# Retention and two gated layers: weights of the fold ahead of the first chunk, the first batch's attention steps moved

**Profile.** How to read it: one execution, slowest core, us unless ns; L and a number is a source line. 1 busy time by engine, 2 the same in 40 slices (tenths; PEclk the granted TensorE clock), 3 DMA queues, 4 the chain that set the end, 5 groups by cost and what they waited for, 6 DMA issues and landing times.

```text
span 939.9 us, 19506 instructions
## 1 busy us (share of the span) xinstructions
PE 925.0 (98%) x7858; PEld 900.6 (96%) x7858; DVE 679.0 (72%) x945; ACT 519.1 (55%) x855; POOL 131.7 (14%) x140
## 2 busy tenths in 40 slices
PE   8989999999999998999999999999999999999998
PEld 7879999999999997999999999999999999999998
DVE  5677797687577778979687698776455454788874
ACT  4648878778778878444344445434232243455443
POOL 1635201101000640000000022720000004100000
PEclk9999999999999999999999999999999999999999
DMA  9947545645633865172512624431311125355421
GB/s 326 330 158 227 183 145 175 214 150 163 211 118 109 271 204 185 64 266 92 200 69 95 229 94 153 180 109 60 102 68 60 58 75 173 131 180 191 151 101 68
DMA packets 78793, 144.17 MB, mean 153 GB/s; under 512 B 7536, under 2 KB 47472, under 8 KB 78704
## 3 DMA queue, kind: packets, MB, share of 16 engines
q1 hardware_dynamic: 76896, 140.58, 43.8%
q10 hardware_dynamic: 1808, 2.36, 0.7%
HBM read 90.48 MB, written 52.43 MB: 152 GB/s over the span
## 4 chain that ended last, share of the span: by engine, by line
PE 89%; DVE 4%; DMA 3%; ACT 2%; issue 2%; SPq 1%; POOL 1%; ACTq 0%; DVEq 0%
PE ps L750 47%; PE ps L828 33%; PE ps L738 4%; PE ps L678 2%; PE ps L685 1%; PE ps L646 1%; DVE x_parts L1508 1%; DMA g_scratch<-g_last 1%; PE ps L653 1%; DMA out_raw<-in_w_out 1%; DVE raw L1487 1%; DMA raw_regions<-in_w_dn 0%; ACT u_buf L1012 0%; DVE weights L1380 0%; DMA raw<-g_scratch 0%
## 5 line engine op out<-in xcount | busy, mean ns | idle before, releaser
L750 PE MATMUL ps<-x_parts,weights 128*128 128x384 f32 x2688 | 474.2, 335 | 0.7 <-ACT g_buf L1023 0.5
L750 PEld LDWEIGHTS ps<-x_parts,weights 128*128 128x128 f32 x2688 | 464.8, 188 | 4.6 <-ACT g_buf L1023 1.5
L828 PE MATMUL ps<-x_parts,weights 128*128 128x384 f32 x2016 | 352.2, 335 | 4.3 <-DVE x_parts L1508 2.8
L828 PEld LDWEIGHTS ps<-x_parts,weights 128*128 128x128 f32 x2016 | 349.1, 188 | 7.1 <-issue 5.0
L1036 ACT CAST x_parts<-raw 128x768 fp32r<-128x768 f32 x168 | 139.9, 837 | 159.0 <-PE ps L828 136.6
L1508 DVE TENSOR_TENSOR x_parts<-raw,x_parts 128x768 fp32r<-128x768 f32 x168 | 162.2, 968 | 60.5 <-ACT x_parts L1036 60.1
L1093 ACT COPY p_buf<-ps 128x384 f32<-128x384 f32 x96 | 46.1, 480 | 139.9 <-PE ps L750 139.9
L1570 DVE TENSOR_TENSOR p_buf<-ps,p_buf 128x384 f32<-128x384 f32 x96 | 53.2, 554 | 84.9 <-PE ps L750 84.9
L1487 DVE TENSOR_TENSOR raw<-raw 128x768 f32<-128x768 f32 x96 | 91.8, 958 | 1.2 <-DMA raw<-g_scratch 0.4
L1302 POOL TENSOR_TENSOR raw_regions<-raw_regions 128x256 f32<-128x256 f32 x25 | 21.9, 878 | 441.7 <-DMA raw_regions<-in_w_up 202.0
L1470 DVE SCALAR_TENSOR_TENSOR g_buf<-g_buf,u_buf 128x384 f32<-128x384 f32 x96 | 60.6, 638 | 25.2 <-ACT u_buf L1014 24.6
(11 more groups left out here) (84 smaller groups left out, 635.7 us busy)
## 6 DMA issues: line engine op xcount, KB each, us to landing
raw<-g_scratch SPq DMA_DIRECT2D x64, 384.0 KB, 5.0
g_scratch<-g_buf SPq DMA_DIRECT2D x96, 192.0 KB, 2.8
keys<-in_chunks SPq DMA_DIRECT2D x24, 512.0 KB, 4.7
p_scratch<-p_buf SPq DMA_DIRECT2D x64, 192.0 KB, 1.9
raw<-p_scratch SPq DMA_DIRECT2D x32, 384.0 KB, 4.9
raw_regions<-in_w_up SPq DMA_DIRECT2D x14, 512.0 KB, 4.5
v_rows<-in_chunks SPq DMA_DIRECT2D x24, 256.0 KB, 5.1
q_cols<-in_chunks SPq DMA_DIRECT2D x24, 256.0 KB, 5.4
```

The lines of the kernel that those rows point to most:

```text
L750: last = nc.tensor.matmul(ps[:, bank, 0:TB], weights[:, region, op, w, kc * P:(kc + 1) * P], x_parts[:, slot, x, kc * TB:(kc + 1) * TB], s ...
L828: last = nc.tensor.matmul(ps[:, lo + mp, 0:TB], weights[:, region, op, w, mp * P:(mp + 1) * P], x_parts[:, slot, x, jj * TB:(jj + 1) * TB] ...
```

**Starting point.**

- median of 3 runs: 940.75 us (939.87 to 941.85)
- the profiled execution: 941.78 us, its span 939.9 us
- PE busy: 925.0 us, 98% of the span
- DVE busy: 679.0 us, 72%
- ACT busy: 519.1 us, 55%
- POOL busy: 131.7 us, 14%
- chain that ended last: PE 89%, DVE 4%, DMA 3%, ACT 2%, issue 2%
- granted TensorE clock: 1.00

**Task.**

```python
def attn(q, k, v):                      # 4 batches, 8 heads, 768 tokens, head size 64
    gamma = 1.0 - 2.0 ** (-5.0 - np.arange(H))
    for t in range(S):
        state = gamma * state + einsum('bhd,bhe->bhde', k[:, :, t], v[:, :, t])
        y[:, :, t] = D ** -0.5 * einsum('bhd,bhde->bhe', q[:, :, t], state)

x = attn(q, k, v) as (3072, 512)
h = x @ w_in                            # 512 x 2048
g = where(h >= 1, h, where(h <= -1, 0, (h + 1) ** 2 / 4))
x = g @ w_out                           # 2048 x 512
out = (((x @ w1) * (x @ w2)) @ w3) @ moe2_w_out     # w1, w2: 512x1024, w3: 1024x1024, 1024x512
```

**Change tried.** The loads of the output weight's blocks 3 to 7 and of w3's step 4 are issued ahead of the constants and of chunk 0 (values, keys, queries); the load of w3's step 5 stays behind chunk 0. `attn_scores(0)` comes after step 3 in place of 2, and the first four `attn_out` come after steps 5, 7, 9 and 11 in place of 4, 6, 8 and 10. VectorE splits w3's step 5 ahead of `attn_probs(0)`, ScalarE decays the state and casts the first x blocks one step later, and GpSimd scales the values of chunk c+2 ahead of the sums of unit c (in place of chunk c+1). The loads of chunks 3 and 4 and of units 2 and 3 are moved by a step.

```diff
--- before.py
+++ after.py
@@ -65,7 +65,7 @@
 FOLD_STEPS += [[(row, jc) for jc in range(4, J2)] for row in range(4)]
 FOLD_STEPS += [[(row, 4 * part + j) for j in range(4)] for row in range(4, J2) for part in range(2)]
 
-OUT_AT = [4, 6, 8, 10, 12, 13]
+OUT_AT = [5, 7, 9, 11, 12, 13]
 W3_SLOTS = 6
 WARM_UP = 9
 FOLD_ORDER = [(kind, n) for n in range(4) for kind in ("w3", "w_out2")]
@@ -482,18 +482,19 @@
             sp.dma_start(w3_raw[:, w3_at(0), LO, 256:512], w3_d[0, :, 256:512]).then_inc(w3_loaded[0], 16)
             for n in range(FOLD_NO["w3", 1], FOLD_NO["w3", 3] + 1):
                 load_fold(n)
+            for n in range(FOLD_NO["w3", 3] + 1, FOLD_NO["w3", 4] + 1):
+                load_fold(n)
             sp.dma_start(consts[:, :], consts_d).then_inc(consts_loaded, 16)
             load_chunk(0)
-            for n in range(FOLD_NO["w3", 3] + 1, FOLD_NO["w3", 5] + 1):
-                load_fold(n)
+            load_fold(FOLD_NO["w3", 5])
             for k in range(len(FOLD_STEPS) - W3_SLOTS):
                 load_fold(FOLD_NO["w3", k + W3_SLOTS])
                 if k == 0:
                     load_chunk(1)
-                if k in (3, 5, 7, 9):
-                    load_chunk(k // 2 + 1)
-                if k in (1, 4, 6, 8):
-                    load_unit(UP_UNIT + (1, 4, 6, 8).index(k))
+                if k in (3, 6, 8, 9):
+                    load_chunk((3, 6, 8, 9).index(k) + 2)
+                if k in (1, 4, 5, 7):
+                    load_unit(UP_UNIT + (1, 4, 5, 7).index(k))
 
             for n in range(LAST + 1):
                 b, q = divmod(n, QUADS)
@@ -875,7 +876,7 @@
                     fold_first()
                 else:
                     fold(n)
-                if n == 2:
+                if n == 3:
                     attn_scores(0)
                 if n in OUT_AT:
                     attn_out(OUT_AT.index(n))
@@ -1102,8 +1103,8 @@
             for n in range(FOLD_NO["w3", 1], FOLD_NO["w3", 5] + 1):
                 fold_piece(n)
             for k in range(len(FOLD_STEPS)):
-                if k % 2 and 0 <= k // 2 - 1 < CPB - 1:
-                    decay_state(k // 2 - 1)
+                if k % 2 == 0 and 0 <= k // 2 - 2 < CPB - 1:
+                    decay_state(k // 2 - 2)
 
                 if W3_SLOTS <= k + W3_SLOTS - 1 < len(FOLD_STEPS):
                     fold_piece(FOLD_NO["w3", k + W3_SLOTS - 1])
@@ -1114,8 +1115,8 @@
                     store_fold(ROW_DONE_AT[k])
                 if k in (5, 7, 9, 11):
                     unit_high((5, 7, 9, 11).index(k))
-                if k in (9, 11):
-                    x_high(1 if k == 9 else 2, 0)
+                if k in (10, 12):
+                    x_high(1 if k == 10 else 2, 0)
 
             act.wait_ge(zeroed, 1)
             snap(C11, 0)
@@ -1317,9 +1318,10 @@
                 nc.gpsimd.tensor_tensor(s4, a12, s2, ALU.subtract).then_inc(stage_summed, 1)
 
             attn_chunk(0)
+            attn_chunk(1)
             for c in range(CPB):
-                if c + 1 < CPB:
-                    attn_chunk(c + 1)
+                if c + 2 < CPB:
+                    attn_chunk(c + 2)
                 if c < 4:
                     unit_sums(c)
 
@@ -1585,10 +1587,9 @@
             nc.vector.memset(half[:, 1:2], 0.0)
             nc.vector.memset(probs[:, 0, :, :], 0.0).then_inc(zeroed, 1)
 
-            for n in range(FOLD_NO["w3", 4] + 1):
+            for n in range(FOLD_NO["w3", 5] + 1):
                 fold_piece(n)
             attn_probs(0)
-            fold_piece(FOLD_NO["w3", 5])
             for k in range(len(FOLD_STEPS)):
                 if k in OUT_AT:
                     done = OUT_AT.index(k)
```

**Effect.** Change in run time: +0.43%.

| | before | changed |
|---|---|---|
| median of 7 runs each, taken together | 941.85 us | 944.99 us (944.55 to 946.43) |
| ratio, 95% interval | | 1.0043 (1.0031 to 1.0056), slower |
| span of the profiled execution | 939.9 us | 943.1 us |
| PE busy | 925.0 us | 925.0 us |
| last step of the fold ends (trace) | 68.86 us | 72.29 us |

TensorE's work is the same, and the difference is there when the fold ends: 3.43 us of the 4.0 us that the ratio gives (0.0043 of 941.85). The two medians are 3.14 us apart and the two traced spans 3.2; the 4.0 us is the upper of these figures.

The account below looks back on a forecast made before the run. It took TensorE to bound the fold and the rest; 0.6 + 0.9 - 0.5 = 1.0 us gained on average, with 940.1 us given for the likeliest case, where most of the large gap stays; range 937.3 to 942.0.

Parts of the forecast that it names:

- TensorE bounds the fold: First 69 us: TensorE nearly always busy, everything after is its own chain, so what the fold saves should reach the end.
- the start: Before step 5: gaps of 1.06 us vanish, 0.5 us of new waiting for chunk 0 comes, so 0.6 us gained.
- the gap of 2.51 us inside step 13: At 57.74 us, waiting for nothing shown: 0.35 chance of vanishing or shrinking, some 0.9 us gained on average.
- a late scaling of y: Outputs 3, 4 and 5, only 2.83 us apart, with unit splits and late unit sums: 0.5 us lost.
- strongest rival: Late unit sum holds ScalarE, state decay, outputs 4 and 5 by about 3 us: 943.2 us; slower overall given 0.12.
- the likeliest case: Whole kernel: the large gap inside step 13 stays, most of it, and the time is 940.1 us.
- the large gap's share: Inside step 13: the some 0.9 us counted on average for the 2.51 us gap vanishing or shrinking.

**Why the prediction was wrong.**

**The main cause.** The changed kernel is 0.43% slower, about 4.0 us. TensorE does the same 925.0 us of work; it waits 4.17 us in two places (2.53 us at 47 us, 1.64 us at 56 us) for VectorE to scale y, the output of the chunk before. Three moves of the change make this wait together:

1. GpSimd scales the values of chunk c+2 ahead of the sums of unit c. These values are still being loaded: the load of chunk 4's was issued at 36.96 us, they were scaled from 42.47 us, and only then came the sums of unit 2, until 48.6 us, though unit 2 itself was not what GpSimd waited for.
2. The loads of chunks 3 and 4 are a step later (those of units 2 and 3 a step earlier), and so is what waits for them.
3. The outputs stand after odd steps, where VectorE's queue has the split of a unit (steps 6, 8, 10) ahead of attention's probs. Before, they stood after the same even steps, with the probs ahead of the split.

As the queues are worked in order, the late sum holds ScalarE's cast of the unit, behind it the state's decay and the next cast of w3, and then VectorE's splits of w3 and of the unit, and then probs, state and y. At the first wait the probs of chunk 3 (its masked scores) start at 47.17 us in place of 39.57; one step of that, 2.83 us, is only the later place of the outputs. Of the rest, 1.8 us is GpSimd itself: it scaled chunk 3's values in 2.80 us beside a split on VectorE, and chunk 4's in 1.04 us with none beside it.

With any one of the three taken back in the changed kernel, the ratio to before falls from 1.0043 to between 1.0013 and 1.0017, and the waits for y from 4.17 us to 0 (values one chunk ahead), 1.6 (loads put back) and 1.04 us (VectorE's unit splits a step later). Done alone in the kernel before, the values two chunks ahead cost nothing (0.9991, no wait for y), and the later outputs 1.16 us of waiting (1.0008, not clear of 1). The moved loads alone were not run.

**Steps of the prediction.**

- That TensorE bounds the fold and what the fold gains or loses reaches the end: held for this change. The fold ends 3.43 us later and the span is 3.2 us longer.
- That the start (the late weights loaded ahead of chunk 0, the first scores a step later) gives 0.6 us: the direction held and the size was low. The trace shows 0.98 us, since no new waiting came: the values were scaled from 14.72 us, not 15.5, and the keys and queries, for which the prediction had only a latest time, were there when step 3 ended. In the four traces with the new start and the later outputs, step 6 began at 25.46 to 25.90 us; less a step of 2.83 us, that is 1.0 to 1.4 us ahead of step 5 in the kernel before (24.05). The new start alone, with the outputs at their old steps, was ahead by 0.14 us when step 5 began, as a gap of 0.66 us opened inside the first output; its ratio was 0.9993 (0.9984 to 1.0002). So the start's gain in the changed kernel is seen only together with the later outputs.
- That the gap of 2.51 us inside step 13 most likely stays: it stayed, at 2.58 us, and moved with its place in the program from 57.74 to 61.08 us. The 0.9 us counted for its shrinking on average were not there; in the other kernels it was 1.16 to 2.86 us, with one trace each, so no run shows how often it shrinks.
- **The step that failed:** 0.5 us for a late scaling of y. It was 4.17 us. The prediction saw the pieces (a unit split of 2.02 us in VectorE's queue, unit sums behind a later chunk's values, ScalarE's decay behind a late unit sum) and even named the chain as its strongest rival, but it priced that at 3 us for outputs 4 and 5 and left it out of the likeliest case. It looked for the trouble in the outputs that now follow each other by one step. The larger wait, 2.53 us, was at the output of chunk 3, two whole steps after the output before: there the distance was no help, as VectorE had met the unit's split first.
- The forecast of 940.1 us does not follow from its own sum of 0.6 + 0.9 - 0.5 us: 940.75 less the 1.0 us gained is 939.75, and without the large gap's share (0.6 - 0.5) it is 940.65. The 940.75 us was a median of three runs; the median of seven is 941.85, so 1.1 us of the miss is the starting point.
- The upper bound of 942.0 us and the rival's 943.2 us were both too low for 944.99 us. The waits less the start's gain account for the trace's difference; the rest of the 4.0 us, 0.6, is less than the kernel before moved between three sets of runs (medians 941.85, 940.89 and 941.77 us). A lower clock is not the cause: the one run of the changed kernel at a mean clock of 1.000 took 944.91 us.

**What is not settled.** With the waits for y gone, by the values one chunk ahead again, the changed kernel should have been below the kernel before by the start's 1.0 us, and its median was 0.17% above it. The trace does not show why: its execution, 941.27 us, was the fastest of twelve, and 0.5 us faster than the traced one of the kernel before (941.78). It does show two costs that the trace of the kernel before lacks: 1.84 us of idle inside step 12 in place of 0.45, and then three to four microseconds at half the granted clock, in which eight matmuls took 3.16 us and not 2.12. Such a stretch is in four of the eight traces, also with the loads put back and with the unit splits a step later, and cost 1.3 to 1.5 us in each. The mean clock of the span was under 1.000 in 12 of 12, 9 of 10 and 9 of 11 runs of these three kernels, and in 10 of 35 of the kernel before beside them.

The clock is only part of the excess. At the same mean clock of 0.998 the kernel with the values one chunk ahead again took 942.32 us (8 runs) and the kernel before 941.39 us (7), 0.9 us apart. Nor is the price of the clock steady over whole runs: the kernel before took 940.13 us at 1.000 (25 runs) against 941.39 at 0.998, but in the other set of runs 941.55 (10) against 942.08 (9). Which part of the change makes the stretch more frequent wasn't shown: the start alone had a mean under 1.000 in 3 of 11 runs, the later steps alone in 8 of 11, the kernel before beside these two in 11 of 21.

**What to carry to other kernels.**

Before moving an operation in a queue that is worked in order, list for the new place what stands directly ahead of it and what that waits for; an operation put one step later can land behind a long one that used to follow it, and two steps of distance on TensorE don't help then. Work brought forward in a queue should have its data there: ahead of work that is ready, it makes the ready work late, and with it every engine downstream. Parts of a change that show no clear cost alone (0.9991 for the values two chunks ahead, 0.9993 for the new start, 1.0008 for the later steps) can cost 0.43% together with the rest of it, so the whole should be traced as one chain of releases and not added up.

**What the runs showed of the hardware.**

- TensorE stood still inside two steps of the fold, always at the same place of the program (after 4 matmuls of step 12 and after 6 of step 13), where no semaphore is waited for: 0.45 and 2.51 us before, 0.72 and 2.58 changed, 1.84 and 1.78 with the values one chunk ahead again, 0.94 and 1.16 with the values two ahead alone. The place is that of the program, not of the time; the length differs between the traces, and as each kernel was traced once, whether it differs between executions of one kernel is not shown. The Trainium skill (Runtime: NRT & Kernel Launch, Instruction fetch mechanics) says that each sequencer fetches its instructions through a DMA queue of its own, ahead of use. The loads run out around the gap inside step 13 (before, 396 GB/s at 56 to 57 us and 69 at 58 to 59), but not around the one inside step 12 (263 GB/s at 51 to 52). No run here shows that a fetch is what TensorE waits for.
- The granted clock fell to 0.50 for three to four microseconds once in four of the eight traces, each time near the end of an idle inside a step (from 0.6 us ahead of it to 1.1 us behind it): 1.84 us (values one chunk ahead again), 2.58 (loads put back), 2.58 (unit splits a step later) and 2.86 (later steps alone). The same idle of 2.51 and 2.58 us left the clock at 1.00 in the traces of the kernel before and of the changed one, so the length of the idle did not decide it. The stretch cost 1.3 to 1.5 us. Only 0.50 and 1.00 were seen in windows that a stretch fills. The Trainium skill (TensorE: Matmul & The Clock Gate, Part 1) has the same two levels, 1.2 and 2.4 GHz; the traces agree.
- GpSimd's third sum of a unit took 2.48 us in the chain at 45.36 us, while VectorE's split of a unit took 2.56 us; apart from each other they took 0.73 us (at 40.88 us in the kernel before) and 2.01 us (there at 34.80). The Trainium skill (GPSIMD Engine Reference, 1. Specifications) says that GpSimd's interface to SBUF, the on-chip memory that both work on, is shared with VectorE and that VectorE's instructions with two SBUF inputs contend with it; this split has two, and the trace agrees. On GpSimd that is 1.75 us (2.48 - 0.73) in the chain ahead of the second wait. The scaling of chunk 3's values, in the chain ahead of the first, took 2.80 us beside such a split and 1.04 us with none beside it.
